# Queries and keys laid out by dimension, the first pair and the seams reordered, and the low exponentials shared between two engines

**Profiler page.** How to read it: one execution, slowest core, us unless ns; L and a number is a source line. 1 busy time by engine, 2 the same in 40 slices (tenths; PEclk the granted TensorE clock), 3 DMA queues, 4 the chain that set the end, 5 groups by cost and what they waited for, 6 DMA issues and landing times.

```text
span 639.5 us, 10827 instructions
## 1 busy us (share of the span) xinstructions
PE 625.6 (98%) x3313; PEld 552.5 (86%) x3313; DVE 409.8 (64%) x741; ACT 393.0 (61%) x604; POOL 368.2 (58%) x260
## 2 busy tenths in 40 slices
PE   8899999999999999999999999999999999999996
PEld 6689999999999989888888888888878888889885
DVE  6686868686777777443335777326777447877682
ACT  3567777777777779454445665446656463767761
POOL 3576989898989864375555444554445814332321
PEclk9999999999999999999999999999999989999999
DMA  7885768695969743344454545363534647999710
GB/s 173 149 183 144 174 165 200 145 232 128 229 138 201 165 129 79 91 135 128 115 153 143 165 131 164 131 221 124 156 120 138 227 182 241 405 397 400 277 48 26
DMA packets 98076, 111.18 MB, mean 174 GB/s; under 512 B 36849, under 2 KB 63819, under 8 KB 98044
## 3 DMA queue, kind: packets, MB, share of 16 engines
q1 hardware_dynamic: 95522, 106.12, 58.4%
q0 software_dynamic: 1600, 3.10, 1.3%
q10 hardware_dynamic: 922, 1.57, 1.2%
HBM read 76.58 MB, written 13.45 MB: 141 GB/s over the span
## 4 chain that ended last, share of the span: by engine, by line
PE 57%; issue 20%; POOL 12%; DMA 4%; DVE 3%; SPq 2%; ACT 1%; POOLq 1%; ACTq 0%; DVEq 0%
PE value_ps L757 14%; POOL wo_lo L1797 7%; PE bank L1005 6%; PE work_ps L708 5%; PE bank L831 5%; PE score_ps L732 5%; PE score_ps L739 5%; POOL wi_lo L1793 4%; PE bank L1045 3%; DMA raw_k<-in_k 3%; PE bank L1016 3%; PE work_ps L693 2%; PE bank L991 1%; SPq L399 1%; PE bank L842 1%
## 5 line engine op out<-in xcount | busy, mean ns | idle before, releaser
L1764 POOL TENSOR_TENSOR probs_lo<-probs,probs_hi 128x772 fp32r<-128x772 f32 x84 | 159.6, 1903 | 34.3 <-ACT probs L1122 34.3
L1797 POOL TENSOR_TENSOR wo_lo<-raw_rows,wo_hi 128x512 fp32r<-128x512 f32 x48 | 62.2, 1295 | 82.8 <-ACT wo_hi L1190 82.7
L1120 ACT ACTIVATE probs_hi<-score_ps 128x768 fp32r<-128x768 f32 x96 | 78.4, 817 | 50.4 <-PE score_ps L739 49.9
L1388 DVE TENSOR_REDUCE half_max<-work_ps 128x1 f32<-128x384 f32 x180 | 96.2, 553 | 20.1 <-PE work_ps L708 15.2
L1491 DVE TENSOR_TENSOR gf<-bank,sig 128x512 f32<-128x512 f32 x48 | 33.2, 691 | 96.7 <-ACT sig L1204 96.7
L1793 POOL TENSOR_TENSOR wi_lo<-raw_rows,wi_hi 128x512 fp32r<-128x512 f32 x48 | 70.2, 1462 | 40.7 <-ACT wi_hi L1143 38.7
L1204 ACT ACTIVATE sig<-bank 128x512 f32<-128x512 f32 x48 | 28.7, 598 | 99.6 <-PE bank L831 99.6
L1122 ACT ACTIVATE probs<-score_ps 128x768 f32<-128x768 f32 x96 | 77.8, 811 | 0.0
L757 PE MATMUL value_ps<-probs_hi,v_hi 128*128 128x386 f32 x192 | 66.6, 347 | 1.2 <-DVE un L1419 0.8
L757 PE MATMUL value_ps<-probs_lo,v_hi 128*128 128x386 f32 x192 | 66.3, 345 | 0.0
L708 PE MATMUL work_ps<-k_mask,q_mask 76*128 76x384 f32 x184 | 64.2, 352 | 1.7 <-DVE half_max L1388 1.1
(11 more groups left out here) (242 smaller groups left out, 1386.2 us busy)
## 6 DMA issues: line engine op xcount, KB each, us to landing
w_raw<-in_moe_w SPq DMA_DIRECT2D x8, 2048.0 KB, 13.0
raw_rows<-in_moe_w_in SPq DMA_DIRECT2D x48, 256.0 KB, 2.7
raw_rows<-in_moe_w_out SPq DMA_DIRECT2D x48, 256.0 KB, 2.7
w_raw<-in_moe_w SPq DMA_DIRECT2D x16, 512.0 KB, 3.6
w_more<-in_moe_w SPq DMA_DIRECT2D x4, 2048.0 KB, 13.4
q_hh<-hi_rows SPq DMA_DIRECT2D x30, 192.0 KB, 3.5
expert_rows<-pad_rows SPq DMA_DIRECT2D x19, 257.0 KB, 4.9
raw_q<-in_q SPq DMA_DIRECT2D x16, 192.0 KB, 3.4
```

The costliest lines, as they stand in the source:

```text
L1120: act.activation(probs_hi[s % RING][:, :, 0:HALF], score_ps[s % 2][:, :, 0:HALF], ACT.Exp, scale=float(D) ** -0.5)
L1388: dve.tensor_reduce(half_max[a][:, x, h:h + 1], ps, AX.X, ALU.max).then_inc(work_free, 1)
L1764: pool.tensor_tensor(probs_lo[s % RING][:], probs[s % 2][:], probs_hi[s % RING][:].bitcast(F32), ALU.subtract).then_inc(probs_ready, 1)
L1797: pool.tensor_tensor(wo_lo[:, s, :], raw_out[:, s, :], wo_hi[:, s, :].bitcast(F32), ALU.subtract).then_inc(wo_ready, 1)
```

**Timings so far.**

- time, median of 3 runs: 640.27 us (639.88 to 641.7)
- the profiled execution: 641.3 us, span 639.5 us, granted clock 0.997
- TensorE busy: 625.6 us, 98% of the span
- VectorE, ScalarE, GpSimd busy: 409.8, 393.0, 368.2 us
- chain that ended last: 57% TensorE, 20% issue, 12% GpSimd, 4% DMA
- DMA packets: 98076, of them 36849 under 512 B

**Task.**

```python
# q, k, v: (2, 8, 768, 64); proj: (64, 6)
q_bits, k_bits = (q @ proj > 0), (k @ proj > 0)        # 6 bits, a bucket for every row
mask = q_bucket[:, :, :, None] == k_bucket[:, :, None, :]
scores = np.where(mask, q @ k^T / 8, -1e9)
attn = exp(scores - max);  attn /= sum(attn) + 1e-9
x = (attn @ v).transpose(0, 2, 1, 3).reshape(1536, 512)
x = silu(x @ w_in) @ w_out                             # 512 -> 2048 -> 512
out = routed_experts(x, w_skip, w_gate, w1, w2)        # 8 experts, the best one for each row
```

**Modification.** q and k are laid out ahead of the launch with the dimensions of two heads on the 128 partitions, so the "T" items are gone: ScalarE rounds the high part out of the loaded rows, and GpSimd subtracts the low part from them. The lists of items and their places are laid out anew, and four "M" and "MT" rows spill into steps 0 and 1 of the next pair. Of the twelve low exponentials of a steady pair, GpSimd makes six and VectorE six (steps 1, 2, 3, 4, 6 and 9); for VectorE's, ScalarE writes the full exponential back over the scores in PSUM, and the next scores in that bank wait for the subtraction. In the first pair the split is 6 and 6, in the last it is 8 on VectorE and 4 on GpSimd, where before VectorE had all twelve. GpSimd makes the normalised rows of the steady pairs; the small constant is added when VectorE reads the sums of products out. In the begin the projection of q is one fp32 matmul on the loaded rows, and the loads and copies come in another order.

```diff
-_T = [("T", 0, x, h) for x in "qk" for h in (0, 1)]
-STEP_ITEMS = [_T[0:2], _T[2:4], _J[0:2], _J[2:4], _M[0:3], _M[3:6], _M[6:9], _M[9:12],
-              _M[12:14] + _MT[0:1] + _M[14:15], _M[15:18], _M[18:21], _M[21:24]]
+STEP_ITEMS = [[], [], [], _J[0:2], _J[2:4], _M[0:3], _M[3:6], _M[6:9], _M[9:12],
+              _M[12:13] + _MT[0:1] + _M[13:14], _M[14:17], _M[17:20]]
+LEFT_ITEMS = [_M[20:23], _M[23:24] + _MT[1:2]]
...
+HIGH_AT = (2, 3), (0, 2)
+LOW_AT = (2, 3), (1, 2)
+VALUES_AT = 6, 3
+LOW_ON_DVE = (4, 5, 6, 8, 9, 10), (1, 2, 3, 4, 6, 9), (1, 3, 5, 7, 8, 9, 10, 11)
...
-                for raw, rows, signal in ((raw_q, q_t, s[0]), (raw_k, k_t, s[1])):
-                    for a in (0, 1):
-                        sp.dma_start(raw[:, :, a, :], rows[:, bass.ds(head + a, 1), :].rearrange("p o (j d) -> p (o j) d", d=D)).then_inc(signal, 16)
+                for raw, rows, signal in ((raw_q, q, s[0]), (raw_k, k, s[1])):
+                    sp.dma_start(raw[:], rows[bass.ds(head * D, P), :]).then_inc(signal, 16)
...
-                    for j in range(3):
-                        rows = raw[:, 3 * h + j].rearrange("p a d -> p (a d)")
-                        last = pe.transpose(bank[:, j * P:(j + 1) * P], rows, ident)
+                if kind == "J" and isinstance(p, int) and p == 0 and x == "q":
+                    if h == 0:
+                        pe.wait_ge(first_in[0], 16)
+                    last = pe.matmul(bank[:, 0:HALF], proj_f[:, 0, :], raw_q[:, cols], start=True, stop=True)
...
                 pe.wait_ge(exp_done, STEPS * p + s + 1)
+                if s >= 2 and s - 2 in LOW_ON_DVE[kind]:
+                    wait_low(pe, p, s - 2, kind)
...
+                raw = raw_q if x == "q" else raw_k
+                for h in (0, 1):
+                    cols = slice(h * HALF, (h + 1) * HALF)
+                    act.copy(hi_rows[:, "qk".index(x), cols], raw[:, cols]).then_inc(hi_ready, 1)
...
+                on_dve, turn = low_turn(p, s, kind)
+                if on_dve:
+                    full = score_ps[s % 2]
+                else:
+                    act.wait_ge(probs_pool, turn + 1)
+                    full = probs[LOW_ON_POOL[kind].index(s) % 2]
+                act.activation(full[:, :, 0:HALF], score_ps[s % 2][:, :, 0:HALF], ACT.Exp,
...
+                dve.tensor_tensor(probs_lo[s % RING][:, :, 0:HALF], score_ps[s % 2][:, :, 0:HALF],
+                                  probs_hi[s % RING][:, :, 0:HALF].bitcast(F32), ALU.subtract).then_inc(probs_dve, 1)
...
-                dve.scalar_tensor_tensor(xf[:, h, :], un[u][:, h, 0:HALF], un[u][:, 0, HALF:HALF + 1], rden[:, h, :],
-                                         ALU.add, ALU.mult).then_inc(xf_ready, 1)
...
+                pool.tensor_tensor(xf[:, h, :], un[u][:, h, 0:HALF], rden[:, h, :], ALU.mult).then_inc(xf_ready, 1)
```

More of the change, by code:

```diff
@@ L70 @@
 C_N = C_SLOT + P
-_T = [("T", 0, x, h) for x in "qk" for h in (0, 1)]
+_X = [(x, h) for x in "qk" for h in (0, 1)]
 _J = [("J", 0, x, h) for x in "qk" for h in (0, 1)]
@@ L372, in features_to, with parts_to @@
             part_to(queue, k_mask[u][a], 0, hi_rows, 1, a, feature_in[a])
[L374 to L379, removed]
+        def parts_to(queue, u, a, which=range(5)):
+            parts = ((q_hh, 0, hi_rows, 0), (q_hh, 1, hi_rows, 0), (k_hl, 0, hi_rows, 1),
+                     (q_lm, 0, lo_rows, 0), (k_hl, 1, lo_rows, 1))
+            for i in which:
+                dst, below, rows, j = parts[i]
+                part_to(queue, dst[u][a], below, rows, j, a, score_in[a])
         def query_masks_to(queue, u, first=False):
@@ L458, in attention_loads @@
                     load_next_v(p, u, next_hp)
+                spread_feature(p + 1, 1 - u, 0, "q")
                 lay_shift(p, u, 1)
-                spread_features(p + 1, 1 - u)
+                spread_feature(p + 1, 1 - u, 1, "q")
+                for a in (0, 1):
+                    spread_feature(p + 1, 1 - u, a, "k")
                 if not first:
                     gather_sums(p - 1)
+                spread_parts(p + 1, 1 - u, 0)
+                if not first:
+                    store_inverse(p - 1)
                 spread_query_masks(p + 1, 1 - u)
@@ L696, in prep @@
                     o = bank[:, 0:HALF]
+                    if isinstance(p, int) and p == 0:
+                        pe.wait_ge(proj_ready, 1)
+                        pe.wait_ge(lo_ready, h + 1)
+                    else:
+                        pe.wait_ge(lo_ready, NX * p + _X.index((x, h)) + 1)
                     pe.matmul(o, proj_hi[:, j, :], hi_rows[:, j, cols], start=True, stop=False)
@@ L719, in prep, with scores @@
                 last.then_inc(work_full, 1)
-            def scores(p, u, s):
+            def scores(p, u, s, kind):
                 a, j = divmod(s, KT)
@@ L743, in scores, with values @@
                     yield
-            def values(p, u, s, first=False):
+            def values(p, u, s, kind):
                 a, j = divmod(s, KT)
@@ L748, in values @@
                     pe.wait_ge(v_ready, 2 * p + 2)
-                pe.wait_ge(probs_ready, STEPS * p + s + 3)
+                wait_low(pe, p, s, kind)
                 hi, lo = probs_hi[s % RING], probs_lo[s % RING]
                 for h in (0, 1):
-                    if j == 0 and not (first and a == 0):
+                    if j == 0 and not (kind == FIRST and a == 0):
                         pe.wait_ge(sums_read, 4 * p + 2 * a - 1 + h)
@@ L761, in values, with pair @@
                         yield
-            def pair(p, u, first=False, with_prep=True):
+            def pair(p, u, kind=STEADY):
+                first, with_prep = kind == FIRST, kind != LAST
                 for s in range(STEPS):
@@ L783, in pair @@
                     prepare(0)
-                    for _ in scores(p, u, s):
+                    for _ in scores(p, u, s, kind):
                         place += 1
@@ L787, in pair @@
                     if s >= LAG:
-                        products = values(p, u, s - LAG, first)
+                        products = values(p, u, s - LAG, kind)
                     elif not first:
-                        products = values(p - 1, 1 - u, STEPS - LAG + s)
+                        products = values(p - 1, 1 - u, STEPS - LAG + s, STEADY)
                     else:
@@ L818, in _ @@
             pe.wait_ge(zeros_ready, NZERO)
-            pair(0, 0, first=True)
+            pe.wait_ge(proj_ready, 1)
+            pair(0, 0, kind=FIRST)
             with pe.Fori(0, PAIRS // 2 - 1) as it:
@@ L822, in _ @@
                 pair(2 * it + 2, 0)
-            pair(PAIRS - 1, 1, with_prep=False)
+            pair(PAIRS - 1, 1, kind=LAST)
             def hidden(n, c, s):
@@ L904, in _ @@
             for s in (STEPS - 2, STEPS - 1):
-                for _ in values(PAIRS - 1, 1, s):
+                for _ in values(PAIRS - 1, 1, s, LAST):
                     pass
@@ L1098, in _, with split_high @@
         def _(act):
[L1099 to L1102 removed]
+            def split_high(p, x):
+                if x == "q" and not (isinstance(p, int) and p == 0):
+                    act.wait_ge(qk_in, 32 * p)
                     for a in (0, 1):
@@ L1143, in split_wi, with pair @@
                 act.copy(wi_hi[:, s], raw_in[:, s]).then_inc(wi_hi_ready, 1)
-            def pair(p, u, hp_before, first=False, last=False):
+            def pair(p, u, hp_before, kind=STEADY):
+                first, last = kind == FIRST, kind == LAST
                 for s in range(STEPS):
-                    for ahead, idx in FIRST_TODO[s] if first else [] if last else [(1, idx) for idx in TODO[s]]:
-                        if item_of(p + ahead, idx)[0] == "T":
-                            split_high(p + ahead, idx)
-                    exponentials(p, s)
-                    if s == LAG - 1 and not first:
-                        read_sums(p - 1, 1 - u, 1)
+                    if not last and s in HIGH_AT[kind]:
+                        split_high(p + 1, "qk"[HIGH_AT[kind].index(s)])
+                    exponentials(p, s, kind, (p - 1, 1 - u, 1) if s == LAG - 1 and not first else None)
                     if s == KT + LAG - 1:
                         read_sums(p, u, 0)
-                    if s == VALUES_AT and not last:
+                    if not last and s == VALUES_AT[kind]:
                         split_values(p + 1, 1 - u)
@@ L1179, in _ @@
             split_values(0, 0)
-            parts_to(act, 0, 1)
-            pair(0, 0, None, first=True)
+            pair(0, 0, None, kind=FIRST)
             with act.Fori(0, PAIRS // 2 - 1) as it:
@@ L1184, in _ @@
                 pair(2 * it + 2, 0, it)
-            pair(PAIRS - 1, 1, PAIRS // 2 - 1, last=True)
+            pair(PAIRS - 1, 1, PAIRS // 2 - 1, kind=LAST)
             def split_wo(n, turn, s):
@@ L1431, in normalise, with pair @@
                 dve.wait_ge(x_ready, 2 * p + h + 1)
[L1433 to L1436 removed]
```

(39 more changed lines are left out.)

218 lines of the change are left out of this document (123 added, 95 removed).

**Outcome.** The edit cost 0.81% of the run time.

| | before | after |
|---|---|---|
| time, median of 7 runs | 640.86 us (639.88 to 641.71) | 646.7 us (644.69 to 649.57) |
| the profiled execution | 641.3 us, span 639.5 us | 646.23 us, span 644.4 us |
| start of pair 1, of pair 7 | 55.0, 232.1 us | 53.2, 237.7 us |
| last pair, from its first to its last exponential | 21.7 us | 22.2 us |

The ratio of after to before is 1.0081, 95% interval 1.0057 to 1.0105: the kernel is slower by 5 to 6 us.

A forecast was written before the change was run, and what follows sets the result against it. TensorE's matmul queue was taken to bound the steady pairs. Gains of 11 us (transposes 9.2, begin 1, idle time 1) less 2 us of waits take 9 us off 640.3: 631.3 us, 8 in 10 between 627.0 and 636.0.

The forecast's parts named there:

- totals fit: Steady pair of some 28.4 us: GpSimd about 21.5 us, VectorE about 25 us, ScalarE near 25 us, so all keep up.
- The transposes, 1.32 us a pair: TensorE, steady pairs: six transposes hold 0.66 us each for q and k; removal gains 9.2 us over seven pairs.
- The loop of scores, exponentials and subtraction, 0.3 us a pair: Steady pairs, score banks held for two exponentials and a subtraction before refilling: 0.3 us wait a pair, 2 us over seven.
- The begin, 1 us: Kernel begin: transposes go, but GpSimd makes low parts of k at about 1.0 instead of 0.5 us; gain 1 us.
- the idle time of the first pair, 1 us: TensorE's 2.3 us idle from 24 to 54 us, partly from slow loads of k, should shrink by 1 us.
- the strongest way to lose: Steady pairs: that loop stalls TensorE 1.7 us a pair, 12 us come back, 641 us; no separate chance given.

**Why the prediction was wrong.**

The prediction said 631.3 us, 627 to 636; measured were 646.7 us. Its sum took 1.32 us of transposes out of each steady pair, gave 0.3 us back for one loop, and held that the other engines keep up ("totals fit"). The transfers had no term. What failed is the keeping up, on VectorE and in SyncE's queue.

**"Totals fit", with VectorE at about 25 us of 28.4.** This step failed. The durations were about right (0.96 us where 1.1 was counted, 0.94 for 1.0), but the sum over a pair hid the steps. A step with three row maxima (1.64 us) and a low exponential (0.96 us) is 2.6 us of VectorE against 2.3 us of TensorE. With these exponentials cut to one column, steps 3 to 10 took 19.2 us instead of 20.6 us: 1.3 us a pair, as much as the transposes were to bring.

**The transfers were not in the sum at all.** This is what the forecast left out. SyncE's queue issues in order. The projections moved one step later, and with them what is issued behind the masks; the load of the next q and k was put ahead of the last copies. The shift row, a transfer of 3 KB, left the queue 22.8 to 24.8 us after a pair's begin instead of 20.4 to 21.1 us, and at the end of pair 2 it took 5.6 us to land. So TensorE's first scores, and ScalarE's copy of q in front of the first exponential, wait for transfers at the seams, where one pair passes into the next. That is where most of the pairs of 31 to 32 us comes from. With VectorE's low exponentials cut to one column, TensorE's wait for that row rose from 1.6 to 7.3 us and took back nearly all that had been gained (644.0 us). With the loads put last again ScalarE waited for the loads instead (645.0 us); with the last copies issued early, and VectorE two low exponentials lighter, the masks and the inverse came late (667.7 us).

**The transposes, 1.32 us a pair.** This is the time that they hold in the chain, taken as time that the pair would lose. Taken away alone from the kernel before, they shortened a steady pair from 29.7 to 29.4 us and the kernel by 2.5 us (638.6 against 641.1 us), with 0.4 us a pair of that test still spent on placeholders. TensorE was busy for 100% of the steady pairs, but ScalarE followed closely: in the two steps where the transposes stood it has four exponentials, four copies of q and k and two of the sums, 5.5 us without a pause, against 4.9 us of TensorE's work in that test. With the 0.9 us that were taken away TensorE had 5.8 us there, so only 0.3 us could be gained (an estimate from these rows). The changed kernel places ScalarE's copies otherwise, and no run measures there what the transposes alone bring. The last steady pair suggests that it is more than 0.3 us: with VectorE's low exponentials cut to one column and the stores of empty rows moved behind attention it took 28.4 us, TensorE's own time, where a pair took 29.7 us before. The kernel before took 28.4 us for that last pair too, but with 163 matmuls in it, hardly more than the 160 of the changed kernel, and not the 172 of its other pairs.

**The loop of scores, exponentials and subtraction, 0.3 us a pair.** About right: in three of the six steady pairs the scores of step 3 waited 0.25 to 0.29 us for VectorE's low part, and with VectorE's exponentials cut to one column the intervals behind steps 2 and 3 became 0.5 us shorter together. It was named as the strongest way to lose, and it was the wrong one. Moving the copies of the sums out of it brought nothing (647.2 us).

**The begin, 1 us, and the idle time of the first pair, 1 us.** The profiled execution has pair 1 start 1.8 us earlier, close to what was counted; that may be luck. In the six variants that kept the begin of the changed kernel and its order, pair 1 started anywhere between 52.1 and 56.3 us (before: 55.0 us), with waits of up to 3.4 us for GpSimd's low rows of q and k in the first pair; this gain cannot be relied on.

**The main cause of the outcome** is thus this: the six steady pairs did not shrink by 1.3 us each, they grew from 177.1 to 184.5 us in all, 7.4 us. Of these, 4.8 us are what pairs 1, 2 and 4 (31.97, 32.15 and 30.72 us) stand above the 30.0 us of a quiet one, without a late transfer. The trace shows them as late transfers: 3.7 us stand at the ends of these pairs, where the first scores and the copies of q wait, and 1.0 us in the middle of pair 2, where VectorE waited for the copy of the sums and TensorE for the masks behind it. The other 2.6 us are the length of the quiet pairs, and they are a difference: VectorE's low exponentials cost 1.3 us a pair in steps 3 to 10, 8 us over six pairs, so all else in the change, the transposes among it, must have gained some 5.4 us, 0.9 us a pair (an estimate, not measured by a run). The price of VectorE's load is shown by a run. That of the transfers is read from the waits in the traces: no run relieved them without a new wait. The two also hide behind each other: with VectorE relieved by 8 us in steps 3 to 10, the sum of the pairs fell by 0.8 us only.

**What to carry to other kernels.**

An engine that is busy for all of a stretch bounds it only by as much as the next engine has to spare: before counting work taken off it as gain, add up every other engine step by step, not over the whole period. Count the issue order and the landing of the last transfer of a period as an engine of its own, above all where the change moves a step that a later issue waits for. And where relief of one wait brings nothing, look at the next wait in the trace before giving the theory up: here, with VectorE's low exponentials cut, the steps became shorter just as expected, and the ends of the pairs longer.

**What was not expected of the hardware.**

With the new layout alone put into the kernel before (664.3 us), VectorE's subtraction with both inputs in SBUF (128x384) took 0.54 us with GpSimd at rest, and up to 6.67 us with GpSimd's own subtractions running; in the kernel before the same subtraction with one input in PSUM took 0.55 us in every steady pair. GpSimd's own low exponentials took 1.94 us with that clash, against 1.90 us in the kernel before. The Trainium skill, page "SBUF — State Buffer", section "Who interferes with whom", says that a VectorE instruction with two SBUF inputs contends with a GpSimd instruction that reads SBUF, and calls the pair of ports that they share an exclusive lock. The trace agrees: one pair of VectorE's subtractions, begun at 119.16 us, ended only 0.9 us after GpSimd paused at 125.4 us. That it can lose to several GpSimd instructions in a row is shown here: four of them passed within the 7.14 us.

A transfer of 3 KB took 5.6 us from issue to landing in the changed kernel, and 6.7 us with VectorE's low exponentials cut to one column, where it followed 960 KB of copies and 768 KB of loads in the same queue. The copies of the sums, of the same size and earlier in the pair, took 2.3 us at the median of the steady pairs there.
